# Tokens in 32-partition quadrants: 512-token tiles, VectorE block transposes in the second softmax and at the output

**Profile.** One profiled execution on the slowest core, in us unless ns is written; L12 is line 12 of the kernel. 1 busy time (PEld: TensorE's weight loads), 2 busy tenths in 40 slices (PEclk: granted clock), 3 DMA queues, 4 the chain that ended last, 5 costly groups with the idle time before them and its releaser, 6 DMA issues.

```text
span 1022.6 us, 14927 instructions
## 1 busy us (share of the span) xinstructions
PE 997.5 (98%) x4984; PEld 841.1 (82%) x4984; DVE 793.2 (78%) x821; ACT 830.5 (81%) x1008; POOL 519.5 (51%) x274
## 2 busy tenths in 40 slices
PE   8899999999999999999999999999999999999987
PEld 5457888888888888888888888888888888888865
DVE  5576977877787787778778777877877787787775
ACT  4466888888888888888888888888888888888875
POOL 0333555555555555555555555555555555554545
PEclk9899999999999999999999999999999999999999
DMA  9510000000000000000000000000000000000000
GB/s 224 154 42 1 1 10 10 2 10 11 1 10 10 10 0 10 10 0 10 10 10 0 10 10 0 10 10 10 0 10 10 0 10 10 10 0 10 11 10 10
DMA packets 7634, 17.34 MB, mean 17 GB/s; under 512 B 824, under 2 KB 856, under 8 KB 7096
## 3 DMA queue, kind: packets, MB, share of 16 engines
q1 hardware_dynamic: 7416, 16.98, 6.4%
q10 hardware_dynamic: 192, 0.02, 0.0%
HBM read 10.61 MB, written 6.39 MB: 17 GB/s over the span
## 4 chain that ended last, share of the span: by engine, by line
PE 90%; DMA 3%; DVE 2%; ACT 2%; POOL 2%; issue 1%; SPq 1%; ACTq 0%; DVEq 0%; POOLq 0%
PE y_ps L324 17%; PE y_ps L325 17%; PE y_ps L326 17%; PE t_ps L502 8%; PE u_ps L325 8%; PE u_ps L326 8%; PE u_ps L324 8%; DMA x_nat<-in_x 2%; PE y_ps L490 1%; PE y_ps L415 1%; POOL gate_lo L944 1%; PE y_ps L527 1%; DVE relu_lo L840 1%; POOL wi_lo L932 1%; DMA w_raw<-in_moe_w_out 1%
## 5 line engine op out<-in xcount | busy, mean ns | idle before, releaser
L944 POOL TENSOR_TENSOR gate_lo<-gate,gate_hi 128x960 fp32r<-128x960 f32 x207 | 468.2, 2262 | 428.8 <-ACT gate_hi L667 428.8
L873 DVE TENSOR_TENSOR gate<-u_ps,angle 128x960 f32<-128x960 f32 x205 | 236.9, 1156 | 99.0 <-ACT angle L636 98.7
L642 ACT ACTIVATE turns<-u_ps 128x960 int32<-128x960 f32 x206 | 200.3, 972 | 128.2 <-PE u_ps L326 128.2
L823 DVE SCALAR_TENSOR_TENSOR angle<-turns,u_ps 128x960 f32<-128x960 int32 x206 | 237.5, 1153 | 77.7 <-ACT turns L642 74.3
L840 DVE SCALAR_TENSOR_TENSOR relu_lo<-t_ps,relu_hi 128x960 fp32r<-128x960 f32 x204 | 234.9, 1151 | 6.6 <-ACT relu_hi L653 6.6
L667 ACT ACTIVATE gate_hi<-gate 128x960 fp32r<-128x960 f32 x207 | 208.8, 1008 | 1.7 <-PE y_ps L326 1.4
L636 ACT ACTIVATE angle<-angle 128x960 f32<-128x960 f32 x208 | 209.1, 1005 | 0.7 <-DVE angle L823 0.5
L653 ACT ACTIVATE relu_hi<-t_ps 128x960 fp32r<-128x960 f32 x204 | 197.9, 970 | 4.0 <-PE t_ps L502 4.0
L324 PE MATMUL y_ps<-gate_hi,wo_hi 128*128 128x480 f32 x414 | 157.5, 381 | 5.0 <-POOL gate_lo L944 4.3
L324 PE MATMUL y_ps<-relu_hi,wo_hi 128*128 128x480 f32 x418 | 158.8, 380 | 1.2 <-DVE relu_lo L840 1.1
L324 PE MATMUL u_ps<-y_hi,wi_hi 128*128 128x480 f32 x412 | 157.7, 383 | 1.6 <-DVE gate L873 1.6
(11 more groups left out here) (133 smaller groups left out, 906.4 us busy)
## 6 DMA issues: line engine op xcount, KB each, us to landing
out<-out_stage SPq DMA_DIRECT2D x26, 240.0 KB, 2.4
x_nat<-in_x SPq DMA_DIRECT2D x12, 480.0 KB, 15.4
wo<-in_moe_w_out SPq DMA_DIRECT2D x1, 1024.0 KB, 21.8
wi<-in_moe_w_in SPq DMA_DIRECT2D x1, 1024.0 KB, 22.2
w_raw<-in_moe_w_in SPq DMA_DIRECT2D x1, 1024.0 KB, 20.5
w_raw<-in_moe_w_out SPq DMA_DIRECT2D x1, 1024.0 KB, 5.1
x_nat<-in_x SPq DMA_DIRECT2D x2, 240.0 KB, 3.3
ind<-in_inducing ACTq DMA_DIRECT2D x1, 16.0 KB, 2.8
```

The costliest lines, as they stand in the source:

```text
L642: act.activation(turns[:, c.ring], u_banks(c), ACT.Identity, bias=0.25).then_inc(turns_set, 1)
L823: dve.scalar_tensor_tensor(out=angle[:, c.ring], in0=turns[:, c.ring], scalar=0.25, in1=u_banks(c), op0=ALU.subtract, op1=ALU.subtract).th ...
L873: dve.tensor_tensor(gate_of(e), u_banks(e), angle[:, e.ring], ALU.mult).then_inc(gate_set, 1)
L944: pool.tensor_tensor(lo[:, 0:n], gate_of(g)[:, 0:n], hi[:, 0:n], ALU.subtract).then_inc(gate_lo_set, 1)
```

**Old kernel.**

| | before |
|---|---|
| median time, us | 1021.42 |
| profiled execution: own time, us | 1024.34 |
| its span, us | 1022.6 |
| busy TensorE / ScalarE / VectorE / GpSimd | 98% / 81% / 78% / 51% |
| TensorE share of the chain that ended last | 90% |
| TensorE busy between 200 and 800 us | 600.00 of 600.00 us, granted clock 1.00 |
| four TensorE transposes of the weights (L415), or of the result (L490), in the chain of waits | 0.41 / 0.44 us |
| first relu_hi of tile 0 starts, us | 70.23 |
| last `t` product starts, us | 977.35 to 977.79 |
| VectorE eviction of 128x480 from PSUM (y_lo, L829) | 0.658 us |

**Computes.**

```python
def mab(q, kv):                       # scale = 1/sqrt(128)
    s = scale * (q @ kv.T)
    s = s - s.max(-1, keepdims=True)
    a = np.exp(s)
    a /= a.sum(-1, keepdims=True) + 1e-09
    return a @ kv
h = mab(inducing, x)                  # 32 x 128
x = mab(x, h)                         # 12480 x 128
t = x @ w_in                          # 2048 wide
x = (np.maximum(t, 0) + alpha * np.minimum(t, 0)) @ w_out
u = x @ w_in2
out = (u * np.cos(u)) @ w_out2
```

**Patch.** Tiles become 24 of 512 tokens and a last one of 192. The tokens are laid out so that 16 consecutive tokens stand in one partition, and 32 partitions (a quadrant) make a tile; the second softmax works on 2048 tokens at a time, transposed by VectorE in 32x32 blocks. The softmax weights of a tile reach `a_t` by 4 DMAs from SBUF to SBUF. The result is transposed out of PSUM by VectorE in 32x32 blocks, which leaves 4 output DMAs per tile with 128 bytes a token. The factor of 2 pi moves from ScalarE's copy of the result into the gate. The first pass has 7 chunks of up to 2048 tokens. The second network's w_out has a buffer of its own, and its load waits for h alone.

```diff
-    TB, J = 120, 4
-    TILE = TB * J
+    J = 4
+    TILE = 512
+    SL = 16
...
+    CHUNKS = [(0, 4), (4, 8), (8, 12), (12, 16), (16, 20), (20, 22), (22, 25)]
...
 # sync
-            sp.wait_ge(wi2_hi_set, 4)
-            sp.wait_ge(wi2_lo_set, 1)
-            sp.dma_start(w2_raw[:], w_out2.rearrange("(p b) c -> p (b c)", b=FB)).then_inc(wo2_in, 16)
+            sp.wait_ge(h_mm, 1)
+            sp.dma_start(wo2[:], w_out2.rearrange("(p b) c -> p (b c)", b=FB)).then_inc(wo2_in, 16)
+            def load_a(n):
+                g = n.q % 4
+                cols = n.cols()
+                for r, half in enumerate((normal_hi, normal_lo, normal_hi, normal_lo)):
+                    sp.dma_start(a_t[32 * r:32 * r + 32, n.slot, cols].bitcast(F32),
+                                 half[32 * g:32 * g + 32, cols].bitcast(F32)).then_inc(a_in[n.slot], 16)
...
-                    sp.dma_start(out_tok[o.I + (o.q - o.slot) // 2, o.slot], out_stage[:, o.slot, :]
-                                 ).then_inc(stage_free[o.slot], 16)
+                    for g in range(C // 32):
+                        rows = out_rest[g] if o.number() == NT - 1 else out_main[o.I + o.q // 4, o.q % 4, g]
+                        sp.dma_start(rows, out_stage[32 * g:32 * g + 32, o.slot, o.cols()].rearrange(
+                            "k (s c) -> k s c", c=32)).then_inc(stage_free[o.slot], 16)
...
 # tensor, in a step
-                n = At(I, q + 1, p, 0)
-                if p == 1 and n.exists():
...
-                    transpose_a(n)
...
-                o = At(I, q - 2, p, 0)
-                if p == (6 if last_steps(I, q, 0) == NP else 4) and o.exists():
-                    pe.wait_ge(y2_sb, o.tile(1))
-                    for j in range(J):
-                        tr = pe.transpose(y2_ps[0:TB, j * C:(j + 1) * C], y2_t[:, j * TB:(j + 1) * TB], ident[:])
-                    tr.then_inc(y2_tr, 1)
...
 # (kept: if d.pair == 0: wait(pe, stage_set, d.tile()))
...
 # scalar, in a step
-                if p == 4 and o.exists() and drain < 0:
-                    act.wait_ge(y2_tr, o.tile(1))
...
-                    act.copy(out_stage[:, o.slot, :], y2_ps[0:TB, :]).then_inc(stage_set, 1)
...
-                    act.activation(y2_t[:], y2_ps[:, 0:TILE], ACT.Copy, scale=TWO_PI).then_inc(y2_sb, 1)
...
 # vector, in a step, after relu_lo
-                n = At(I, q + 1, p, 0)
-                if p == 0 and n.exists():
-                    copy_a(n)
+                if p == (6 if drain >= NP else 4):
+                    o = At(I, q - 2, p, 0)
+                    if o.exists():
+                        dve.wait_ge(y2_mm, o.tile(NP, NP))
+                        dve.wait_ge(stage_free[o.slot], o.in_slot() * 64)
+                        dve.transpose(out_stage[:, o.slot, o.cols()], y2_ps[:, o.cols()]).then_inc(stage_set, 1)
...
+                if more and q == 1 and p == 3:
+                    second_sum(I + 1)
+                if more and q == 2 and p == 1:
+                    normal_transpose(I + 1)
...
-                    dve.tensor_tensor(gate_of(e), u_banks(e), angle[:, e.ring], ALU.mult).then_inc(gate_set, 1)
+                    dve.scalar_tensor_tensor(out=gate_of(e), in0=u_banks(e), scalar=TWO_PI, in1=ring_of(angle, e),
+                                             op0=ALU.mult, op1=ALU.mult).then_inc(gate_set, 1)
...
 # gpsimd
-            pool.tensor_tensor(wi2_lo[:], w2_raw.rearrange("c (p b) -> c b p", b=FB), wi2_hi[:], ALU.subtract
-                               ).then_inc(wi2_lo_set, 1)
+            def w_in2_lo(b):
+                pool.wait_ge(wi2_hi_set, b // 4 + 1)
+                pool.tensor_tensor(wi2_lo[:, b:b + 4], wi2.rearrange("c (p b) -> c b p", b=FB)[:, b:b + 4],
+                                   wi2_hi[:, b:b + 4], ALU.subtract).then_inc(wi2_lo_set, 1)
```

More of the change, by code:

```diff
@@ L151, in attention_and_two_ffns @@
         hs_ps = (y1_ps, y2_ps)
-        x_in = [sem(f"x_in{i}") for i in range(NT // XT)]
-        x_in_second = sem("x_in_second")
+        X_LOADS = [(0, 4), (4, 8), (8, 16)] + [(T * SL, T * SL + SL) for T in range(1, NX)]
+        x_in = [sem(f"x_in{i}") for i in range(len(X_LOADS))]
+        x_rest_in = sem("x_rest_in")
         ind_in, alpha_in, wi1_in, wo1_in, wi2_in, wo2_in = (
@@ L187, in attention_and_two_ffns @@
         gate_lo_half = sem("gate_lo_half")
-        y2_sb, y2_tr, stage_set = sem("y2_sb"), sem("y2_tr"), sem("stage_set")
+        stage_set = sem("stage_set")
         stage_free = [sem("stage_free0"), sem("stage_free1")]
         def tiles(eng, body):
[L196 to L204, removed]
+            for q in range(4):
+                body(0, q)
+            with eng.Fori(1, NX - 1) as I:
+                for q in range(4):
+                    body(I, q)
+            for q in range(4):
+                body(NX - 1, q)
+            for q in range(3):
+                body(NX, q)
         class At:
@@ L216, in exists, with number, in_slot, cols @@
             def exists(self):
-                return not self.static or 0 <= 2 * self.I + self.q < NT
+                return not self.static or 0 <= 4 * self.I + self.q < NT
+            def number(self):
+                return 4 * self.I + self.q if self.static else None
             def tile(self, more=0, times=1):
-                return self.I * (2 * times) + (self.q * times + more)
+                return self.I * (4 * times) + (self.q * times + more)
             def pairs(self, more=0):
                 return self.tile(self.pair + more, NP)
+            def in_slot(self):
+                return self.I * 2 + self.q // 2 + 1
+            def cols(self):
+                return slice(0, REST if self.number() == NT - 1 else TILE)
         def first_steps(I, q, p):
@@ L292, in _, with load_x @@
         def _(sp):
[L293 to L300, removed]
-            sp.dma_start(wi1[:], w_in).then_inc(wi1_in, 16)
-            sp.dma_start(w2_raw[:], w_in2).then_inc(wi2_in, 16)
-            sp.wait_ge(wi2_hi_set, 4)
-            sp.wait_ge(wi2_lo_set, 1)
-            sp.dma_start(w2_raw[:], w_out2.rearrange("(p b) c -> p (b c)", b=FB)).then_inc(wo2_in, 16)
+            def load_x(i):
+                lo, hi = X_LOADS[i]
+                T = lo // SL
+                sp.dma_start(x_nat[:, lo:hi, :], x_main[T, :, lo - T * SL:hi - T * SL, :]).then_inc(x_in[i], 16)
+            for i in range(6):
+                load_x(i)
+            sp.dma_start(wo1[:], w_out.rearrange("(p b) c -> p b c", b=FB)).then_inc(wo1_in, 16)
+            for i in range(6, len(X_LOADS)):
+                load_x(i)
+            sp.dma_start(x_nat_rest[:], x_rest).then_inc(x_rest_in, 16)
+            sp.dma_start(wi1[:], w_in).then_inc(wi1_in, 16)
+            sp.dma_start(wi2[:], w_in2).then_inc(wi2_in, 16)
+            sp.wait_ge(h_mm, 1)
[6 more added lines that the diff above has]
+                                 half[32 * g:32 * g + 32, cols].bitcast(F32)).then_inc(a_in[n.slot], 16)
+            sp.wait_ge(normal_hi_set, 1)
+            sp.wait_ge(normal_lo_set, 1)
+            load_a(At(0, 0, 0, 0))
+            load_a(At(0, 1, 0, 0))
             def tile(I, q):
@@ L331, in _, with x_transposes @@
             pe.transpose(y1_ps[:, 0:M], ind[:], ident[0:M, 0:M]).then_inc(ind_tr, 1)
[L335 to L338, removed]
+            def x_transposes(k):
+                wait(pe, xt_sb[k % 2], k // 2)
+                if k == NG:
+                    pe.wait_ge(x_rest_in, 16)
                     for j in range(J):
-                        tr = pe.transpose(t_ps[:, t % 2, j * TB:(j + 1) * TB], x_nat[:, t * J + j, :],
-                                          ident[0:TB, 0:TB])
-                    tr.then_inc(xt_tr, 1)
+                        tr = pe.transpose(t_ps[:, 0, j * RP:(j + 1) * RP], x_nat_rest[:, j, :], ident[0:RP, 0:RP])
+                else:
+                    pe.wait_ge(x_in[x_load_of(k)], 16)
+                    for j in range(J):
+                        tr = pe.transpose(t_ps[:, k % 2, j * 128:(j + 1) * 128], x_nat[:, 4 * k + j, :], ident[:])
+                tr.then_inc(xt_tr, 1)
@@ L353, in first_scores @@
+                if hi > NG:
+                    for j in range(J):
+                        mm = pe.matmul(u_ps[M * j:M * (j + 1), c % 2, 128 * (full - lo):first_cols(c)], ind_t[:],
+                                       x_t_rest[:, j:REST:J], start=True, stop=True)
                 mm.then_inc(s1_mm, 1)
             def exp_transposes(c):
+                lo, hi = CHUNKS[c]
                 pe.wait_ge(s1_exp, c + 1)
                 wait(pe, exp_sb, c - 1)
-                for t in range(XT):
-                    tr = pe.transpose(u_ps[0:TB, 2 + c % 2, t * J * M:(t + 1) * J * M], exp_t[:, c % 2, t, :], ident[:])
+                for k in range(hi - lo):
+                    n = RP if lo + k == NG else 128
+                    tr = pe.transpose(u_ps[0:n, 2 + c % 2, k * 128:(k + 1) * 128],
```

(162 more changed lines are left out.)

525 lines of the change are left out of this document (253 added, 272 removed).

**Estimate beforehand.** The prediction took TensorE as the bottleneck in the tiles. To 1021 us it added 43 us lost in the tiles and subtracted gains of 11 us at the start and 8 us at the end: 1045 us, range 1022 to 1062.

**After the run.** The edit cost 9.4% of the run time.

The changed kernel takes 1117.11 us, the median of 4 runs (1113.91 to 1118.59), against 1020.46 us of the kernel before in the same comparison. The ratio is 1.0942, with a 95% interval of 1.0906 to 1.0977: it is 9.4% slower. The profiled execution has a span of 1116.7 us, 94.1 us longer than the 1022.6 us of before.

What follows compares the result with a forecast made beforehand.

Steps and rivals of the forecast that it cites:

- the wait: Step 4 of a tile: TensorE waits for relu_lo (gap 1.8 us), the block transpose (0.7 us) and semaphores (0.1 us).
- the start: Before the tiles: w_in2's split and the w_out2 load leave the chain, a longer softmax chain enters; about 11 us net gain.
- the end: Closing of the kernel: a last tile of 192 tokens drains in shorter operations, gaining about 8 us.
- The tile without the wait: TensorE's 161 matmuls of 512 columns should take 37.3 us, with the transposes taken off TensorE.
- the 20 us predicted: Over 24 tiles without a new wait: 0.9 us saved per 512-token tile against 38.2 us before, some 20 us.
- TensorE stands 2.6 us in each tile: In the tiles, nothing gives the wait back; a tile takes 40.0 us, 1.8 us more, about 43 us lost over 24.
- The rival named in the prediction: In the tiles, VectorE transposes before TensorE wants the bank, hiding the wait; kernel near 983 us; chance of faster 0.12.

**Why the prediction was wrong.**

The prediction was 1045 us, 1022 to 1062, and the changed kernel took 1117.11 us. It named the wait that is the main cause and had the direction right, but it left out what this wait does to the clock, and its terms for the start and the end had the wrong sign.

**The main cause is the place of the output transpose on VectorE.** TensorE wants the bank of the second network's result for the next tile in step 4 of a tile, and VectorE empties it in that same step only behind angle and relu_lo; angle waits for ScalarE's `turns`, the step ahead of it, and `turns` for the last product `u` of that step. TensorE stood 57.1 us for it, 2.48 us on average in 23 waits, and 22 tiles needed another 32.7 us of busy time, most of it by the lower clock after these waits. With nothing changed but the transpose put first in its step, the kernel took 1028.13 us instead of 1117.11 us. With it between angle and relu_lo, it took 1061.8 us. The kernel before, with its own copy moved from ScalarE to that late place on VectorE and nothing else, took 1087.09 us instead of 1020.75 us.

**The wait, predicted at 2.6 us a tile, measured 2.48 us.** The step held: TensorE waits for relu_lo and the transpose behind it, and nothing gives the wait back, since TensorE had no slack. The block transpose of 128x512 took 0.706 us where 0.7 us had been taken. That the size came so close is in part luck. The usual wait was 2.26 us (17 of 23), since relu_lo ended 1.59 us after TensorE wanted the bank and not 1.8 us. Five waits of 3.20 us lift the mean, and their cause is in no term of the prediction: every fourth tile the sums of the second softmax, 0.68 and 1.36 us, stand on VectorE in the step ahead and make it late.

**The tile without the wait, predicted at 37.3 us, measured 37.55 us.** Steps of 20 products are 4.67 us apart at full clock where the kernel before had 4.34 us, a little more than 512/480 of it. Taking the transposes off TensorE did save time as argued: with the transpose first, 11264 tokens took 830.8 us against 839.9 us before, 9.1 us less. That is about half of the 20 us predicted, because a product of 512 columns costs 0.2333 us (4.665 us by 20) and not 0.2317 us, 161 times in each of 22 tiles, which is 5.5 us, and because 4.9 us of wait are left.

**The step that failed most: "TensorE stands 2.6 us in each tile", as the whole price of the wait.** The prediction put the clock behind the wait at nothing, without a reason. After 16 of the 23 waits the granted clock was under 1.00 in the next 8 us; in one stretch it was 0.50 for 5.5 us, with matmuls 0.43 us apart instead of 0.23 us. The price is read from busy time: TensorE made the same 22 tiles in 858.10 us of work in the changed kernel, and in 825.40 us with the transpose first. With the transpose in the middle of its step the same tiles took 828.94 us of work at a clock of 1.00, so 3 to 4 us of these 32.7 us may come with the waits themselves, and about 29 us with the clock. A tile took 41.53 us, which is 37.55 us of products, 2.48 us of wait and 1.50 us of slower work, and the prediction had 40.0 us. In 22 tiles this is about 33 us of the 72 us by which the forecast missed; the start has about 28 us of them, the end about 11 us.

**The start, predicted to gain 11 us, lost 17.3 us.** The low half's split in one piece and the load behind it did leave the chain, but they had held up only the third relu of tile 0. The prediction took the chain's relu at 70.23 us for the first one, which came at 58.48 us. In the changed kernel the first came at 72.91 us. There the products of the last chunk of the first pass, 24 in the trace, take 5.78 us ahead of h, where 16 took 0.67 us before; h is there 9.5 us later, and the granted clock is 0.54 from 50 to 60 us. With the transpose first and matmuls of no use added in TensorE's waits there, the clock stayed at 1.00 in that stretch and tile 0's result came 5.6 us earlier in the trace (144.5 instead of 150.1 us). But the kernel's time, 1024.96 us instead of 1028.13 us, is not clear of the noise, and without such matmuls one execution's first relu_hi came 4 us earlier than another's by itself. So the lower clock and the larger last chunk both delay the start, and their shares stay open.

**The end, predicted to gain 8 us, lost 3.0 us.** A last tile of 192 tokens is shorter, but about as many tokens were still open at the point where the end begins (12480 tokens less 11264 and tile 0: 704 against 736). In that stretch TensorE stood 12.0 us, against 11.0 us before: 4.9 us of them for GpSimd's gate_lo (4.3 us before), and 2.6 us for the late transpose. With the transpose first the end took 46.5 us, and before 45.3 us. So about 2 us of the miss are the late transpose, and why the rest of the gain did not come was not tried.

**The rival named in the prediction**, a transpose early enough to be hidden, is the kernel with the transpose first in its step. It was given 983 us and took 1028.13 us. The wait fell away as told, and the loss by the clock with it. But 983 us took over the gains of the start and the end: this kernel's own start (+12.7 us instead of -11) and end (+1.2 us instead of -8) account for 33 us of the difference, and the tiles, which gained 9 us and not 19, for 10 more. So the new layout, with the transpose at the best place that was tried, is 0.6% slower than the kernel before (1.0039 to 1.0084): in its trace the start loses 12.7 us and the end 1.2 us, and the tiles give back 9.1 us.

**What to carry to other kernels.**

When an eviction moves from one engine to another, ask at which place of that engine's own order it lands, and what stands ahead of it: here 1.2 us of relu_lo in front of a transpose of 0.7 us made most of a loss of 9%. Ask too what stands there only in every fourth tile, since it makes some of the waits longer than the usual one. Price a new wait on TensorE as the wait and the clock after it, and read in the trace after how many of the waits the clock fell. When the chain of waits shows an operation first at some time, ask for that operation's first instruction too, since the chain shows only the one that counted last.

**What the runs showed of the hardware.**

How often the granted clock fell went with the length of a wait that returns once in some 40 us. The table counts the waits for the output transpose or copy in four kernels, and after how many the mean clock of the next 8 us was under 1.00.

| length of the wait, us | kernel | waits | clock fell after |
|---|---|---|---|
| 0.94 to 0.95 | changed, transpose first | 5 | 0 |
| 1.13 | changed, transpose in the middle | 18 | 0 |
| 2.07 to 2.08 | changed, transpose in the middle | 4 | 0 |
| 1.99 to 2.08 | before, copy on VectorE behind relu_lo | 24 | 8 |
| 2.26 to 2.27 | changed | 17 | 11 |
| 3.20 to 3.21 | changed | 5 | 5 |

Three more waits were in the closing tiles, where TensorE has others too: 0.18 us (transpose first) and 2.59 us (changed) without a fall, 2.13 us (transpose in the middle) with one. Waits of one length, 2.08 us and 2.26 us alike, went both ways, so the length is not all that decides; what else does was not tried. A few waits of 0.4 to 0.9 us close to each other, with TensorE busy 2.89 of 5.00 us between 45 and 50 us, were also followed by a mean clock of 0.54 in the next 10 us.

What standing costs beside itself went the same way. Against the kernel with the transpose first, TensorE was busy 32.7 us more over 22 tiles of the changed kernel for 50.1 us more of standing, which is 0.65 us for each us, and with the transpose in the middle 3.5 us more for 25.8 us, which is 0.14. The kernel before with its copy put late was busy 18.0 us more over 23 tiles for 47.5 us of standing, which is 0.38.

A VectorE transpose of 128x512 float32 in 32x32 blocks out of PSUM took 0.706 us, about as long as a plain VectorE copy of 120x512 (0.679 to 0.692 us). The 96 output DMAs of the full tiles, which write 128 bytes a token, landed after 2.2 us (median), and TensorE waited for none of them.
